# Other places for VectorE's differences and ScalarE's roundings in each half expert, and the sums of x for the next phase made partly one half ahead

### Which function is being tuned?

```python
def _moe_ref(x, w_gate, w1, w2):           # w1: 8 x 512 x 1024, w2: 8 x 1024 x 512
    ...
    for e in range(E):
        h = np.maximum(x @ w1[e], 0.0)
        ye = h @ w2[e]
        out += P[:, e:e + 1] * ye
    ...
def _moe2_ref(x, domain_probs, w1, w2):    # 4 experts
    p = domain_probs / (domain_probs.sum(-1, keepdims=True) + 1e-09)
    ...
    for e in range(E):
        h = np.maximum(x @ w1[e], 0.0)
        out += p[:, e:e + 1] * (h @ w2[e])
```

### What was edited?

The order of TensorE's and GpSimd's work and all products stay. Four things differ.

- VectorE: the four differences for half q + 1 stood together at the start of half q. Now the first two stand after the low part number 5, the third after the second `add_c22`, the fourth after low part number 7.
- ScalarE: the seven roundings of the operands of half q + 1 stood behind the last relu of half q. Now they are spread from behind the last `keep_u4` on.
- The sums of x for the next phase, eight steps in the last half of a phase, are now twelve steps (fewer temporary results, so more subtractions of low parts). Seven of them, those of two sums, run in the half before the last into `first_sum` and `last_sum`, tiles of their own; the rest run in the last half. The rounding of the sum `X_S2` moves between the roundings of w1.
- At the start of phases 1 to 3 the first `keep_s1` no longer waits for all four sums; the first `keep_u4` waits for one of them.

```diff
--- before.py
+++ after.py
@@ -105,7 +105,8 @@
         hh_hi = sb("hh_hi", [P, FC // 2, 2 * SIDE], F32R)
         hh_lo = sb("hh_lo", [P, FC // 2, 2 * SIDE], F32R)
         last_sum = sb("last_sum", [P, 2, SIDE])
-        sb("hh_pad", [P, 2 * FC * BLOCK - 2 * FC * SIDE - 2 * SIDE])
+        first_sum = sb("first_sum", [P, 2, SIDE])
+        sb("hh_pad", [P, 2 * FC * BLOCK - 2 * FC * SIDE - 4 * SIDE])
         with ExitStack() as first:

             v_sb = [first.enter_context(nc.sbuf_tensor(f"v_sb{i}", [P, 2, HALF * P], F32)) for i in range(2)]
@@ -1225,14 +1226,14 @@
             return [x[:, 2 * k:2 * k + 2, cols] for x in (x_hi, x_lo)]

         X_S1, X_S3, X_S2, X_S4 = range(X_SUMS)
+        SUM_OF = {P6: X_S2, P7: X_S3, P5: X_S1, P3: X_S4}

         def x_operand(i, sb_):

             if i in (P1, P2, P4):
                 side, k = {P1: (0, 0), P2: (0, 1), P4: (1, 1)}[i]
                 return x_side(sb_, side, k)
-            which = {P6: X_S2, P7: X_S3, P5: X_S1, P3: X_S4}[i]
-            return [x_sums[:, which, part, :, :] for part in range(2)]
+            return [x_sums[:, SUM_OF[i], part, :, :] for part in range(2)]


         def load_half(sp, ph, p, hf):
@@ -1248,17 +1249,21 @@
             sp.dma_start(raw_w2, w2[e, hf * HALF_F:(hf + 1) * HALF_F, :].rearrange("(i p) d -> p i d", p=P)
                          ).then_inc(w2_in, 16)

-        def differences(dve, q):
-
-            dve.wait_ge(w1_in, 16 * (q + 1))
-
-            at_least(dve, ops_done, HALF_OPS * q)
-            dve.tensor_tensor(t1, b12, b11, ALU.subtract).then_inc(diff_done, 1)
-            dve.wait_ge(diff_done, 4 * q + 1)
-            dve.tensor_tensor(t3, b22, b12, ALU.subtract).then_inc(diff_done, 1)
-            dve.tensor_tensor(t2, b22, t1, ALU.subtract).then_inc(diff_done, 1)
-            dve.wait_ge(diff_done, 4 * q + 3)
-            dve.tensor_tensor(t4, b21, t2, ALU.subtract).then_inc(diff_done, 1)
+        def difference(dve, q, i):
+
+            if i == 0:
+                dve.wait_ge(w1_in, 16 * (q + 1))
+                at_least(dve, ops_done, HALF_OPS * q)
+                dve.tensor_tensor(t1, b12, b11, ALU.subtract).then_inc(diff_done, 1)
+            elif i == 1:
+                dve.wait_ge(diff_done, 4 * q + 1)
+                dve.tensor_tensor(t3, b22, b12, ALU.subtract).then_inc(diff_done, 1)
+            elif i == 2:
+                dve.wait_ge(diff_done, 4 * q + 2)
+                dve.tensor_tensor(t2, b22, t1, ALU.subtract).then_inc(diff_done, 1)
+            else:
+                dve.wait_ge(diff_done, 4 * q + 3)
+                dve.tensor_tensor(t4, b21, t2, ALU.subtract).then_inc(diff_done, 1)

         def round_w1_op(act, q, i):

@@ -1310,33 +1315,69 @@
             sb_ = PHASES[ph][2]
             (a11, a11_lo), (a12, a12_lo) = ([x.bitcast(F32) for x in x_side(sb_, 0, k)] for k in range(2))
             (a21, a21_lo), (a22, a22_lo) = ([x.bitcast(F32) for x in x_side(sb_, 1, k)] for k in range(2))
-            fourth = last_sum[:, :, :] if ph else r0

             def then(instruction):

                 instruction.then_inc(sum_step, 1)
-                dve.wait_ge(sum_step, 8 * ph + i + 1)
+                dve.wait_ge(sum_step, steps_until(ph) + i + 1)
+            if ph == 0:
+                if i == 0:
+                    then(dve.tensor_tensor(r0, a21, a21_lo, ALU.add))
+                if i == 1:
+                    then(dve.tensor_tensor(r1, a22, a22_lo, ALU.add))
+                if i == 2:
+                    then(dve.tensor_tensor(r1, r0, r1, ALU.add))
+                if i == 3:
+                    then(dve.tensor_tensor(r2, a11, a11_lo, ALU.add))
+                if i == 4:
+                    then(dve.tensor_tensor(r0, r2, r0, ALU.subtract))
+                if i == 5:
+                    then(dve.tensor_tensor(r2, r1, r2, ALU.subtract))
+                if i == 6:
+                    then(dve.tensor_tensor(r0, a12, r2, ALU.subtract))
+                if i == 7:
+                    then(dve.tensor_tensor(r0, r0, a12_lo, ALU.add))
+                return
+            one, four = first_sum[:, :, :], last_sum[:, :, :]
             if i == 0:
-                then(dve.tensor_tensor(r0, a21, a21_lo, ALU.add))
+                then(dve.tensor_tensor(one, a21, a21_lo, ALU.add))
             if i == 1:
-                then(dve.tensor_tensor(r1, a22, a22_lo, ALU.add))
+                then(dve.tensor_tensor(one, one, a22, ALU.add))
             if i == 2:
-                then(dve.tensor_tensor(r1, r0, r1, ALU.add))
+                then(dve.tensor_tensor(one, one, a22_lo, ALU.add))
             if i == 3:
-                then(dve.tensor_tensor(r2, a11, a11_lo, ALU.add))
+                then(dve.tensor_tensor(four, a12, one, ALU.subtract))
             if i == 4:
-                then(dve.tensor_tensor(r0, r2, r0, ALU.subtract))
+                then(dve.tensor_tensor(four, four, a12_lo, ALU.add))
             if i == 5:
-                then(dve.tensor_tensor(r2, r1, r2, ALU.subtract))
+                then(dve.tensor_tensor(four, four, a11, ALU.add))
             if i == 6:
-                then(dve.tensor_tensor(fourth, a12, r2, ALU.subtract))
+                then(dve.tensor_tensor(four, four, a11_lo, ALU.add))
             if i == 7:
-                then(dve.tensor_tensor(fourth, fourth, a12_lo, ALU.add))
-
-        SUM_READY = {X_S1: 3, X_S3: 5, X_S2: 6, X_S4: 8}
+                then(dve.tensor_tensor(r1, one, a11, ALU.subtract))
+            if i == 8:
+                then(dve.tensor_tensor(r1, r1, a11_lo, ALU.subtract))
+            if i == 9:
+                then(dve.tensor_tensor(r2, a11, a21, ALU.subtract))
+            if i == 10:
+                then(dve.tensor_tensor(r2, r2, a11_lo, ALU.add))
+            if i == 11:
+                then(dve.tensor_tensor(r2, r2, a21_lo, ALU.subtract))
+
+        FIRST_STEPS, STEPS, AHEAD = 8, 12, 7
+
+        def steps_until(ph):
+            return 0 if ph == 0 else FIRST_STEPS + STEPS * (ph - 1)
+
+        def sum_order(ph):
+            return [X_S1, X_S3, X_S2, X_S4] if ph == 0 else [X_S2, X_S1, X_S3, X_S4]
+
+        def sum_steps(ph):
+            return {X_S1: 3, X_S3: 5, X_S2: 6, X_S4: 8} if ph == 0 else {X_S1: 3, X_S4: 7, X_S2: 9, X_S3: 12}

         def raw_sum(ph, i):
-            return {X_S1: r1, X_S3: r0, X_S2: r2, X_S4: last_sum[:, :, :] if ph else r0}[i]
+            return ({X_S1: r1, X_S3: r0, X_S2: r2, X_S4: r0} if ph == 0 else
+                    {X_S1: first_sum[:, :, :], X_S3: r2, X_S2: r1, X_S4: last_sum[:, :, :]})[i]

         def round_x_sum(act, ph, i):

@@ -1345,11 +1386,11 @@
             else:

                 act.wait_ge(c_mm, 4 * 2 * PHASES[ph][0])
-            act.wait_ge(sum_step, 8 * ph + SUM_READY[i])
+            act.wait_ge(sum_step, steps_until(ph) + sum_steps(ph)[i])
             act.activation(x_sums[:, i, 0, :, :], raw_sum(ph, i), ACT.Copy).then_inc(sums_hi_done, 1)

         def rest_of_x_sum(dve, ph, i):
-            dve.wait_ge(sums_hi_done, X_SUMS * ph + i + 1)
+            dve.wait_ge(sums_hi_done, X_SUMS * ph + sum_order(ph).index(i) + 1)
             dve.tensor_tensor(x_sums[:, i, 1, :, :], raw_sum(ph, i), x_sums[:, i, 0, :, :].bitcast(F32),
                               ALU.subtract).then_inc(sums_done, 1)

@@ -1366,8 +1407,8 @@
             if g == 0:
                 pe.wait_ge(ops_done, HALF_OPS * q + i + 1)

-                if begins and i in (P6, P7, P5, P3):
-                    pe.wait_ge(sums_done, X_SUMS * ph + {P5: 1, P7: 2, P6: 3, P3: 4}[i])
+                if begins and i in SUM_OF:
+                    pe.wait_ge(sums_done, X_SUMS * ph + sum_order(ph).index(SUM_OF[i]) + 1)

         def side_p1(pe, ph, q, g, begins):

@@ -1497,9 +1538,9 @@
             act.wait_ge(a_mm, 6 * q + 3 * g + 1)

             at_least(act, added, 6 * (q - 1) + 3 if g == 0 else 6 * q + 1)
-            if begins and g == 0:
-
-                act.wait_ge(sums_done, X_SUMS * (ph + 1))
+            if begins and ph == 0 and g == 0:
+
+                act.wait_ge(sums_done, X_SUMS)
             act.activation(s1, chain_a[g], ACT.Copy).then_inc(kept_done, 1)

         def keep_u2(act, q, g):
@@ -1508,8 +1549,11 @@
             at_least(act, added, 6 * q if g == 0 else 6 * q + 4)
             act.activation(u2, chain_a[g], ACT.Copy).then_inc(kept_done, 1)

-        def keep_u4(act, q, g):
+        def keep_u4(act, ph, q, g, begins):
             act.wait_ge(a_mm, 6 * q + 3 * g + 3)
+            if begins and ph > 0 and g == 0:
+
+                act.wait_ge(sums_done, X_SUMS * ph + sum_order(ph).index(X_S2) + 1)

             at_least(act, added, 6 * (q - 1) + 5 if g == 0 else 6 * q + 2)
             act.activation(u4, chain_a[g], ACT.Copy).then_inc(kept_done, 1)
@@ -1547,25 +1591,36 @@
                 relu_c11(act, q, 0)
                 keep_u2(act, q, 0)
                 round_w2_piece(act, q, hf, 1)
-                keep_u4(act, q, 0)
+                keep_u4(act, ph, q, 0, new)
```

(70 more changed lines are left out.)

### Where does the old version spend its time?

How to read it: one execution, slowest core, us unless ns; L and a number is a source line. 1 busy time by engine, 2 the same in 40 slices (tenths; PEclk the granted TensorE clock), 3 DMA queues, 4 the chain that set the end, 5 groups by cost and what they waited for, 6 DMA issues and landing times.

```text
span 1939.6 us, 24828 instructions
## 1 busy us (share of the span) xinstructions
PE 1708.2 (88%) x8423; PEld 1507.6 (78%) x8423; DVE 1019.0 (53%) x1708; ACT 677.9 (35%) x1371; POOL 706.1 (36%) x475
## 2 busy tenths in 40 slices
PE   7999978989988998899899889988988997899899
PEld 5877767878878887788787788877877886788788
DVE  7777375444444444764444444447554447444444
ACT  4555223233323323343333233233433323332332
POOL 3343023442433343343324333433433344334322
PEclk8999989999999999999899999999999998999999
DMA  6343011111121111111111121111112112111120
GB/s 180 109 130 104 35 45 44 62 47 65 43 65 65 43 65 47 63 44 66 44 65 43 65 65 43 65 51 58 44 66 66 43 65 76 65 45 58 51 65 33
DMA packets 70926, 121.13 MB, mean 62 GB/s; under 512 B 5824, under 2 KB 18112, under 8 KB 70848
## 3 DMA queue, kind: packets, MB, share of 16 engines
q1 hardware_dynamic: 69760, 118.02, 18.6%
q10 hardware_dynamic: 1088, 2.10, 0.4%
HBM read 116.96 MB, written 3.15 MB: 62 GB/s over the span
## 4 chain that ended last, share of the span: by engine, by line
issue 40%; PE 24%; POOL 21%; DVE 10%; DMA 3%; ACT 1%; POOLq 0%; ACTq 0%; SPq 0%; DVEq 0%
POOL w_ops L1283 14%; POOL w_lo L1302 7%; PE h_ps L901 3%; PE h_ps L902 3%; PE h_ps L903 3%; DMA stage<-moe_w 3%; PE y_ps L903 2%; PE y_ps L902 2%; PE y_ps L901 2%; DVE stage L1258 2%; PE x_ps L637 1%; PE pt_ps L620 1%; PE s_ps L606 1%; DVE acc L1611 1%; PE s_ps L303 1%
## 5 line engine op out<-in xcount | busy, mean ns | idle before, releaser
L1283 POOL TENSOR_TENSOR w_ops<-stage,w_ops 128x512 fp32r<-128x512 f32 x176 | 244.1, 1397 | 633.4 <-ACT w_ops L1278 633.4
L901 PE MATMUL y_ps<-w_hi,hh_hi 128*128 128x512 f32 x1056 | 413.3, 391 | 3.1 <-DVE acc L1611 3.0
L903 PE MATMUL y_ps<-w_hi,hh_lo 128*128 128x512 f32 x1056 | 413.6, 392 | 0.0
L902 PE MATMUL y_ps<-w_lo,hh_hi 128*128 128x512 f32 x1056 | 412.8, 391 | 0.0
L1302 POOL TENSOR_TENSOR w_lo<-stage,w_hi 128x1024 fp32r<-128x1024 f32 x88 | 221.6, 2519 | 457.0 <-ACT w_hi L1297 457.0
L901 PE MATMUL h_ps<-x_sums,w_ops 128*128 128x384 f32 x528 | 195.5, 370 | 201.4 <-ACT work L1509 184.6
L901 PEld LDWEIGHTS h_ps<-x_sums,w_ops 128*128 128x128 f32 x528 | 110.9, 210 | 217.7 <-ACT work L1509 136.9
L1590 DVE SCALAR_TENSOR_TENSOR hh_lo<-work,hh_hi 128x384 fp32r<-128x384 f32 x264 | 181.2, 686 | 131.0 <-ACT hh_hi L1532 96.8
L1611 DVE SCALAR_TENSOR_TENSOR acc<-y_ps,gate,acc 128x512 f32<-128x512 f32 x168 | 125.9, 749 | 204.7 <-PE y_ps L903 204.2
L901 PEld LDWEIGHTS y_ps<-w_hi,hh_hi 128*128 128x128 f32 x1056 | 198.3, 188 | 43.6 <-DVE acc L1611 6.1
L903 PEld LDWEIGHTS y_ps<-w_hi,hh_lo 128*128 128x128 f32 x1056 | 198.1, 188 | 42.0
(11 more groups left out here) (192 smaller groups left out, 3079.1 us busy)
## 6 DMA issues: line engine op xcount, KB each, us to landing
stage<-moe_w SPq DMA_DIRECT2D x88, 1024.0 KB, 5.0
v_sb<-v_windows SPq DMA_DIRECT2D x24, 256.0 KB, 3.2
k_raw<-k_twice SPq DMA_DIRECT2D x24, 256.0 KB, 2.9
k_sb<-k_windows SPq DMA_DIRECT2D x12, 256.0 KB, 2.8
q_raw<-q_twice SPq DMA_DIRECT2D x24, 128.0 KB, 3.1
result<-acc SPq DMA_DIRECT2D x12, 256.0 KB, 2.0
stage<-moe_w SPq DMA_DIRECT2D x4, 512.0 KB, 4.8
stage<-moe_w ACTq DMA_DIRECT2D x4, 512.0 KB, 4.4
```

The costliest lines, as they stand in the source:

```text
L901: pe.matmul(dst, w_hi, m_hi, start=first, stop=False, skip_group_check=adds_on)
L902: pe.matmul(dst, w_hi, m_lo, start=False, stop=False, skip_group_check=adds_on)
L903: return pe.matmul(dst, w_lo, m_hi, start=False, stop=last, skip_group_check=adds_on)
L1283: pool.tensor_tensor(w1_op(i, 1), RAW_OPS[i], w1_op(i, 0).bitcast(F32), ALU.subtract).then_inc(ops_done, 1)
```

### How long did it take before?

| | before |
|---|---|
| median of 3 runs, us | 1940.21 |
| profiled execution, its own time, us | 1941.36 |
| its span, us | 1939.6 |
| TensorE busy (matmuls), us | 1708.2 (88%) |
| VectorE busy, us | 1019.0 (53%) |
| ScalarE busy, us | 677.9 (35%) |
| GpSimd busy, us | 706.1 (36%) |
| mean granted TensorE clock, share of full | 0.949 |

### Faster or slower?

The kernel now needs 14.2% less time.

The changed kernel took 1663.21 us (median of 4 runs, 1662.59 to 1664.61), against 1939.47 us (4 runs, 1934.54 to 1942.70) before: a ratio of 0.858, 95% interval 0.856 to 0.860. The forecast was 1680 us, between 1655 and 1735 us.

A forecast was written before the change was run, and what follows sets the result against it. The prediction took TensorE to bound the kernel, busy without a gap outside one pause per half. 1940 less 201 (pauses) less 73 (clock) gave 1666, plus 14 (new waits) 1680 us, between 1655 and 1735 us.

The forecast's parts named there:

- VectorE's program order: At each half's start, differences ahead of `add_c11` hold `keep_u2`; moving them ends TensorE's pauses, 201.4 us with phase starts.
- The second gain, the clock: Around each half's pause the granted clock averages 0.81 over 9.00 us; without the pause 73 us go over 43 halves.
- New waits: Moved differences stand ahead of the second `add_c22`, a low part and the first output addition: 0.3 us per half, 14 us.
- the rival: All four moved differences take 2.73 us, delaying TensorE some 6 us per half: about 1955 us; chance of slower 0.02.

### Why was the prediction right?

**The main cause: VectorE's program order.** Before, VectorE made the four differences of the next half's weights at the start of every half, as soon as the load had landed. `add_c11`, the relu and ScalarE's copy `keep_u2`, which TensorE needs before it can go on with product P5, stood behind them, and 4.77 us of pause came of it in the half shown. The prediction said that this pause, 201.4 us in all with the three at phase starts, would go. It went: TensorE waits 0.0 us there now. With only the differences moved the kernel took 1679.8 us against 1940.7 us, so this part alone gives 260.9 us of a total near 277 us.

**The earlier roundings were not the cause.** With only ScalarE's roundings moved the weights landed early enough (VectorE waited 2.0 us for them in all, in place of 57.8 us), yet the kernel took 1851.9 us and 2.9 of 4.3 us of the pause stayed in each half, because the differences still stood ahead of `add_c11`. On top of the moved differences the roundings are worth 7.7 us. Of these, 3.8 us are shorter pauses at phase starts and 3.0 us are waits on output additions. The two parts overlap: 88.8 us alone, 7.7 us behind the other.

**The second gain, the clock.** The prediction read a granted clock of 0.81 over the 9.0 us around a pause and made 1.7 us per half of it, 73 us. The amount is right, but it had the place wrong: the clock did not fall in the pause. The kernel before has 1.00 in it and 0.56 for the 3.9 us behind it, and 0.44 x 3.9 is the same 1.7 us:

```profile
1035.50:1040.60 5.10, 0.37 (x3) 0.05 (x1) 4.42 (x5) 0.91 (x3) 1.75 (x1) 1.00 0.00 0
1040.60:1044.50 3.90, 3.86 (x13) 3.86 (x14) 0.76 (x2) 1.42 (x2) 2.37 (x1) 0.56 0.00 0
```

TensorE's busy time fell by 84.4 us in all, and the mean granted clock rose from 0.949 to 0.993. The stretches behind the first 270 us tell where (TensorE's busy time is the second number of each row, behind the length of the stretch): before 1459.4 us, with only the differences moved 1382.4 us, with the roundings moved too 1382.7 us, in the changed kernel 1375.5 us.

```profile
270.00:1940.00 1670.00, 1459.37 (x6912) 1311.87 (x6912) 828.26 (x1122) 555.15 (x1033) 625.43 (x389) 0.95 0.17 56
270.00:1677.00 1407.00, 1382.42 (x6912) 1248.86 (x6912) 805.51 (x1121) 555.70 (x1033) 625.99 (x389) 0.99 0.20 66
270.00:1671.00 1401.00, 1382.66 (x6912) 1250.54 (x6912) 842.83 (x1121) 555.95 (x1033) 673.30 (x389) 0.99 0.20 66
270.00:1661.00 1391.00, 1375.50 (x6912) 1241.89 (x6912) 863.31 (x1134) 555.40 (x1033) 677.32 (x389) 1.00 0.20 67
```

So the 43 pauses had cost 77.0 us of it, 1.8 us each against the 1.7 us forecast. Another 7 us went with the three pauses at phase starts, on which the prediction put no clock: the 30 us around each had a granted clock of 0.89 with the sums as before and of 1.00 in the changed kernel. What a pause costs does not go by its length alone: in one execution each, this busy time was 83.9 us above the changed kernel's with pauses of 4.3 us, 57.8 us with pauses of 2.9 us (roundings moved alone), and 67.5 us with pauses of 2.3 us and some of 0.7 us (GpSimd's low part of w2 moved alone).

**New waits.** The prediction put 14 us on them, 0.3 us in each half (over 43 halves that is 12.9 us), for output products behind a late VectorE. In a half from the middle of a phase there were none, and in all the waits on output additions rose from 3.0 to 9.5 us, by 6.5 us. The place was wrong, then, and that the size is of the right order is luck. The 9.5 us are three times 3.2 us, all in the last half of a phase. There the change puts two steps of the sums of x (lines 1357 and 1359) ahead of the second output addition. In VectorE's timeline of the kernel after they take 2 us each, with GpSimd at its low parts beside them (a step of the same shape takes 0.95 us at 707.43 us), and TensorE waits 2.30 us for the addition behind them (and 0.88 us for the next one):

```profile
697.97 2.05 DVE L1357 TENSOR_TENSOR work<-first_sum,x_hi 128x768 f32<-128x768 f32 x1
700.05 1.91 DVE L1359 TENSOR_TENSOR work<-work,x_lo 128x768 f32<-128x768 f32 x1
702.00 0.75 DVE L1666 SCALAR_TENSOR_TENSOR acc<-y_ps,gate,acc 128x512 f32<-128x512 f32 x1
```

```profile
702.81 0.50 PE L902 MATMUL y_ps<-w_hi,hh_hi 128*128 128x512 f32 x1 [2.30 <-DVE acc L1666]
```

It is the main cause over again in small: work that isn't needed yet, ahead of work that is. The moved sums pay all the same: with the differences and roundings moved and the sums as before, the kernel took 1672.1 us, 8.9 us more than the changed kernel, with 13.0 us of waits at phase starts that the changed kernel does not have.

The two terms, 11 us too little for the clock and 7.5 us too much for new waits, come to 19 us, against 17 us between 1680 and 1663 us.

**Why the rival did not come.** The kernel could have been slower if all four differences ran as slowly as the one of 2.73 us. The prediction priced this at 1955 us, which its own terms do not give: 43 new pauses of 6 us and their 73 us of clock, on 1666 us, come to 1997 us. The length of 2.73 us is not the instruction's own. With GpSimd's low part of w2 moved away from it, it took 692 ns and the kernel before took 1849.0 us. With only the roundings moved, another difference took 2.73 us, the one that then met the same GpSimd instruction. In the changed kernel three of the four differences start while GpSimd is idle or are not held up (means of 685, 692 and 682 ns), and the fourth takes 1299 ns:

```profile
L1266 DVE TENSOR_TENSOR diff_last<-stage,diff_sb 128x512 f32<-128x512 f32 x44 | 57.1, 1299 | 0.0
L1645 DVE SCALAR_TENSOR_TENSOR hh_lo<-h_ps,hh_hi 128x384 fp32r<-128x384 f32 x88 | 48.0, 545 | 0.7 <-ACT hh_hi L1584 0.7
L1260 DVE TENSOR_TENSOR stage<-stage 128x512 f32<-128x512 f32 x44 | 30.4, 692 | 1.5
L1257 DVE TENSOR_TENSOR diff_sb<-stage 128x512 f32<-128x512 f32 x44 | 30.1, 685 | 0.0
L1263 DVE TENSOR_TENSOR diff_sb<-stage,diff_sb 128x512 f32<-128x512 f32 x44 | 30.0, 682 | 0.0
```

What met GpSimd in its place are the low parts of h with both inputs in the on-chip buffer: their mean rose from 686 to 1058 ns, 98 us of additional VectorE time. It cost nothing that the profile shows: TensorE has no wait behind them.

**What stays open.** Why the earlier roundings take away the 3.0 us of waits on output additions, and what the two steps of the sums would cost behind the second output addition, which was not tried. The sums part was run only as what is missing from the other two (8.9 us), not alone.

### What carries over to other kernels?

An instruction that is off the path can hold it up when it stands, in the engine's program order, ahead of one that is on the path. It then costs its length, less what the engine would have waited there anyway: here differences of 4.8 us made a pause of 2.9 us with the load there in time. Look at what ended the wait, then at what that engine did just before, and ask which of it was needed by then. Work for the next stage belongs where its engine waits anyway, and a wait for a load, put ahead of work on the path, makes the load's landing time a part of that path. Before summing two parts of a change, ask if they shorten the same pause: here one gave 88.8 us alone and 7.7 us behind the other.

### What did the runs show of the hardware?

- A VectorE subtraction with both inputs in SBUF waits for a GpSimd subtraction that began before it. Before, VectorE's instruction began at 1035.06 us and took 2.73 us, to 1037.79 us. GpSimd's had begun at 1034.39 us and ended at 1037.25 us, so VectorE finished 0.54 us behind it. Alone the same instruction takes 0.69 us:

```profile
1034.39 2.86 POOL L1302 TENSOR_TENSOR w_lo<-stage,w_hi 128x1024 fp32r<-128x1024 f32 x1 [5.41 <-ACT w_hi L1297]
```

  The Trainium skill says this in "SBUF — State Buffer", section "Who interferes with whom": a VectorE instruction with two SBUF inputs contends with a GpSimd instruction that reads SBUF, and the later one is blocked until the earlier one has ended. The traces agree: with GpSimd's instruction moved away this difference fell from a mean of 2319 to 692 ns. In the changed kernel, where more low parts of h meet GpSimd, the low parts with one input in PSUM kept their length (557 ns before, 545 ns after), those with both in SBUF went from 686 to 1058 ns.
- The granted clock fell behind a pause of under 3 us too, but not behind each. With only the roundings moved, TensorE stood still for 2.99 us and went on with matmuls of 0.33 to 0.35 us behind the first one; from 1.6 us after its start on, matmuls of the same shape took 0.52 us:

```profile
1025.70 0.44 PE L901 MATMUL h_ps<-x_sums,w_ops 128*128 128x384 f32 x1 [2.99 <-ACT work L1509]
1025.98 0.34 PE L902 MATMUL h_ps<-x_sums,w_ops 128*128 128x384 f32 x1
...
1027.61 0.52 PE L901 MATMUL h_ps<-x_hi,w_ops 128*128 128x384 f32 x1
```

  In the same execution TensorE paused five times for 2.96 to 2.99 us between 315 and 460 us, and the granted clock stayed at 1.00. With GpSimd's low part moved away, a pause of 2.64 us was followed by a stretch at 1.00 too. The two stretches, one of each kernel:

```profile
315.00:460.00 145.00, 130.12 (x652) 116.88 (x651) 76.00 (x103) 52.93 (x99) 60.83 (x38) 1.00 0.19 59
```

```profile
1026.50:1034.00 7.50, 4.86 (x27) 4.32 (x26) 4.13 (x7) 4.59 (x8) 3.12 (x2) 1.00 0.00 0
```

  In the kernel before, with 4.77 us of pause, the matmuls behind it ran at a granted clock of 0.56, near the lower of the two levels (1.2 of 2.4 GHz), while it was at 1.00 in the pause.
